# The finished tile transposed by VectorE instead of TensorE, in a kernel of attention and two feed-forward networks

### Which function is being tuned?

```python
# x: 12480 x 128; inducing: 32 x 128; both networks 128 -> 2048 -> 128; all fp32
def mab(q, kv):
    a = softmax(q @ kv.T / sqrt(128))
    return a @ kv
h = mab(inducing, x)
y = mab(x, h)
h1 = y @ w_in                                   # first network
y = (maximum(h1, 0) + alpha * minimum(h1, 0)) @ w_out
h2 = y @ w_in2                                  # second network
out = (h2 * cos(h2)) @ w_out2
```

### What does the change do?

The four TensorE transposes of the finished tile, the copy ahead of them (`y2_t`) and the copy behind them are taken out. VectorE transposes the tile from `y2_ps` into `out_stage` in 32x32 blocks, so that partition 32g + k holds, for each block b of 32 tokens, the channels 32g to 32g + 31 of token 32b + k. Four DMAs (one for each g) store it in pieces of 32 channels, 128 bytes. The factor 2 pi, which the copy `y2_t` applied, moves into the gate product. Since tokens must now stand in order in the columns, the copy to `a_t` reads its bank with a stride and writes in order.

```diff
-    out_tok = out.rearrange("(i q p j) c -> i q p (j c)", q=2, p=TB, j=J)
+    DB = TILE // 32
+    out_tok = out.rearrange("(i q b k) (g c) -> i q g k b c", q=2, b=DB, k=32, c=32)
-        y2_t = sb("y2_t", [128, TILE])
-        out_stage = sb("out_stage", [TB, 2, J * C])
+        out_stage = sb("out_stage", [128, 2, TILE])
 # sync engine
-                    sp.dma_start(out_tok[o.I + (o.q - o.slot) // 2, o.slot], out_stage[:, o.slot, :]
-                                 ).then_inc(stage_free[o.slot], 16)
+                    for g in range(C // 32):
+                        sp.dma_start(out_tok[o.I + (o.q - o.slot) // 2, o.slot, g],
+                                     out_stage[32 * g:32 * g + 32, o.slot].rearrange("k (b c) -> k b c", c=32)
+                                     ).then_inc(stage_free[o.slot], 16)
 # tensor engine
-                o = At(I, q - 2, p, 0)
-                if p == (6 if last_steps(I, q, 0) == NP else 4) and o.exists():
-                    pe.wait_ge(y2_sb, o.tile(1))
-                    for j in range(J):
-                        tr = pe.transpose(y2_ps[0:TB, j * C:(j + 1) * C], y2_t[:, j * TB:(j + 1) * TB], ident[:])
-                    tr.then_inc(y2_tr, 1)
 # scalar engine
-                if p == 4 and o.exists() and drain < 0:
-                    act.wait_ge(y2_tr, o.tile(1))
-                    act.wait_ge(stage_free[o.slot], 16 * (o.I + (o.q - o.slot) // 2 + 1))
-                    act.copy(out_stage[:, o.slot, :], y2_ps[0:TB, :]).then_inc(stage_set, 1)
-                if p == 3 and o.exists():
-                    act.wait_ge(y2_mm, o.pairs(1))
-                    wait(act, y2_tr, o.tile())
-                    act.activation(y2_t[:], y2_ps[:, 0:TILE], ACT.Copy, scale=TWO_PI).then_inc(y2_sb, 1)
 # vector engine
-                dve.tensor_copy(a_t[:, n.slot], at_bank(n)[:, 0:TILE]).then_inc(at_sb, 1)
+                dve.tensor_copy(a_t[:, n.slot].rearrange("k (p j) -> k p j", j=J),
+                                at_bank(n)[:, 0:TILE].rearrange("k (j p) -> k p j", j=J)).then_inc(at_sb, 1)
+                def channels_to_tokens():
+                    o = At(I, q - 2, p, 0)
+                    if o.exists():
+                        dve.wait_ge(y2_mm, o.tile(NP, NP))
+                        dve.wait_ge(stage_free[o.slot], 64 * (o.I + (o.q - o.slot) // 2 + 1))
+                        dve.transpose(out_stage[:, o.slot, :], y2_ps[:, 0:TILE]).then_inc(stage_set, 1)
+
+                if p == (6 if drain >= NP else 4):
+                    channels_to_tokens()
-                    dve.tensor_tensor(gate_of(e), u_banks(e), angle[:, e.ring], ALU.mult).then_inc(gate_set, 1)
+                    dve.scalar_tensor_tensor(out=gate_of(e), in0=u_banks(e), scalar=TWO_PI, in1=angle[:, e.ring],
+                                             op0=ALU.mult, op1=ALU.mult).then_inc(gate_set, 1)
-                if p == 3 and o.exists() and drain >= 0:
-                    dve.wait_ge(y2_tr, o.tile(1))
-                    dve.wait_ge(stage_free[o.slot], 16 * (o.I + (o.q - o.slot) // 2 + 1))
-                    dve.tensor_copy(out_stage[:, o.slot, :], y2_ps[0:TB, :]).then_inc(stage_set, 1)
```

More of the change, by code:

```diff
@@ L187, in attention_and_two_ffns @@
         gate_lo_half = sem("gate_lo_half")
-        y2_sb, y2_tr, stage_set = sem("y2_sb"), sem("y2_tr"), sem("stage_set")
+        stage_set = sem("stage_set")
         stage_free = [sem("stage_free0"), sem("stage_free1")]
@@ L311, in tile @@
                     sp.wait_ge(stage_set, o.tile(1))
-                    sp.dma_start(out_tok[o.I + (o.q - o.slot) // 2, o.slot], out_stage[:, o.slot, :]
-                                 ).then_inc(stage_free[o.slot], 16)
+                    for g in range(C // 32):
+                        sp.dma_start(out_tok[o.I + (o.q - o.slot) // 2, o.slot, g],
+                                     out_stage[32 * g:32 * g + 32, o.slot].rearrange("k (b c) -> k b c", c=32)
+                                     ).then_inc(stage_free[o.slot], 16)
             tiles(sp, tile)
             for s in stage_free:
-                sp.wait_ge(s, 16 + 16 * (NT // 2))
+                sp.wait_ge(s, 64 + 64 * (NT // 2))
         @block.tensor
@@ L667, in step @@
                     act.activation(halves_of(g)[0], gate_of(g), ACT.Copy).then_inc(gate_hi_set, 1)
-                o = At(I, q, p, LAG_D)
-                if p == 3 and o.exists():
-                    act.wait_ge(y2_mm, o.pairs(1))
-                    wait(act, y2_tr, o.tile())
-                    act.activation(y2_t[:], y2_ps[:, 0:TILE], ACT.Copy, scale=TWO_PI).then_inc(y2_sb, 1)
                 if drain < DRAIN:
@@ L899, in _ @@
             for k in range(2):
-                pool.memset(credit[:, k:k + 1], 0.0).then_inc(stage_free[k], 16)
+                pool.memset(credit[:, k:k + 1], 0.0).then_inc(stage_free[k], 64)
             def weights_of_a(n):
```

### What did one profiled run look like?

How to read it: one execution, slowest core, us unless ns; L and a number is a source line. 1 busy time by engine, 2 the same in 40 slices (tenths; PEclk the granted TensorE clock), 3 DMA queues, 4 the chain that set the end, 5 groups by cost and what they waited for, 6 DMA issues and landing times.

```text
span 1022.6 us, 14927 instructions
## 1 busy us (share of the span) xinstructions
PE 997.5 (98%) x4984; PEld 841.1 (82%) x4984; DVE 793.2 (78%) x821; ACT 830.5 (81%) x1008; POOL 519.5 (51%) x274
## 2 busy tenths in 40 slices
PE   8899999999999999999999999999999999999987
PEld 5457888888888888888888888888888888888865
DVE  5576977877787787778778777877877787787775
ACT  4466888888888888888888888888888888888875
POOL 0333555555555555555555555555555555554545
PEclk9899999999999999999999999999999999999999
DMA  9510000000000000000000000000000000000000
GB/s 224 154 42 1 1 10 10 2 10 11 1 10 10 10 0 10 10 0 10 10 10 0 10 10 0 10 10 10 0 10 10 0 10 10 10 0 10 11 10 10
DMA packets 7634, 17.34 MB, mean 17 GB/s; under 512 B 824, under 2 KB 856, under 8 KB 7096
## 3 DMA queue, kind: packets, MB, share of 16 engines
q1 hardware_dynamic: 7416, 16.98, 6.4%
q10 hardware_dynamic: 192, 0.02, 0.0%
HBM read 10.61 MB, written 6.39 MB: 17 GB/s over the span
## 4 chain that ended last, share of the span: by engine, by line
PE 90%; DMA 3%; DVE 2%; ACT 2%; POOL 2%; issue 1%; SPq 1%; ACTq 0%; DVEq 0%; POOLq 0%
PE y_ps L324 17%; PE y_ps L325 17%; PE y_ps L326 17%; PE t_ps L502 8%; PE u_ps L325 8%; PE u_ps L326 8%; PE u_ps L324 8%; DMA x_nat<-in_x 2%; PE y_ps L490 1%; PE y_ps L415 1%; POOL gate_lo L944 1%; PE y_ps L527 1%; DVE relu_lo L840 1%; POOL wi_lo L932 1%; DMA w_raw<-in_moe_w_out 1%
## 5 line engine op out<-in xcount | busy, mean ns | idle before, releaser
L944 POOL TENSOR_TENSOR gate_lo<-gate,gate_hi 128x960 fp32r<-128x960 f32 x207 | 468.2, 2262 | 428.8 <-ACT gate_hi L667 428.8
L873 DVE TENSOR_TENSOR gate<-u_ps,angle 128x960 f32<-128x960 f32 x205 | 236.9, 1156 | 99.0 <-ACT angle L636 98.7
L642 ACT ACTIVATE turns<-u_ps 128x960 int32<-128x960 f32 x206 | 200.3, 972 | 128.2 <-PE u_ps L326 128.2
L823 DVE SCALAR_TENSOR_TENSOR angle<-turns,u_ps 128x960 f32<-128x960 int32 x206 | 237.5, 1153 | 77.7 <-ACT turns L642 74.3
L840 DVE SCALAR_TENSOR_TENSOR relu_lo<-t_ps,relu_hi 128x960 fp32r<-128x960 f32 x204 | 234.9, 1151 | 6.6 <-ACT relu_hi L653 6.6
L667 ACT ACTIVATE gate_hi<-gate 128x960 fp32r<-128x960 f32 x207 | 208.8, 1008 | 1.7 <-PE y_ps L326 1.4
L636 ACT ACTIVATE angle<-angle 128x960 f32<-128x960 f32 x208 | 209.1, 1005 | 0.7 <-DVE angle L823 0.5
L653 ACT ACTIVATE relu_hi<-t_ps 128x960 fp32r<-128x960 f32 x204 | 197.9, 970 | 4.0 <-PE t_ps L502 4.0
L324 PE MATMUL y_ps<-gate_hi,wo_hi 128*128 128x480 f32 x414 | 157.5, 381 | 5.0 <-POOL gate_lo L944 4.3
L324 PE MATMUL y_ps<-relu_hi,wo_hi 128*128 128x480 f32 x418 | 158.8, 380 | 1.2 <-DVE relu_lo L840 1.1
L324 PE MATMUL u_ps<-y_hi,wi_hi 128*128 128x480 f32 x412 | 157.7, 383 | 1.6 <-DVE gate L873 1.6
(11 more groups left out here) (133 smaller groups left out, 906.4 us busy)
## 6 DMA issues: line engine op xcount, KB each, us to landing
out<-out_stage SPq DMA_DIRECT2D x26, 240.0 KB, 2.4
x_nat<-in_x SPq DMA_DIRECT2D x12, 480.0 KB, 15.4
wo<-in_moe_w_out SPq DMA_DIRECT2D x1, 1024.0 KB, 21.8
wi<-in_moe_w_in SPq DMA_DIRECT2D x1, 1024.0 KB, 22.2
w_raw<-in_moe_w_in SPq DMA_DIRECT2D x1, 1024.0 KB, 20.5
w_raw<-in_moe_w_out SPq DMA_DIRECT2D x1, 1024.0 KB, 5.1
x_nat<-in_x SPq DMA_DIRECT2D x2, 240.0 KB, 3.3
ind<-in_inducing ACTq DMA_DIRECT2D x1, 16.0 KB, 2.8
```

The lines of the kernel that those rows point to most:

```text
L642: act.activation(turns[:, c.ring], u_banks(c), ACT.Identity, bias=0.25).then_inc(turns_set, 1)
L823: dve.scalar_tensor_tensor(out=angle[:, c.ring], in0=turns[:, c.ring], scalar=0.25, in1=u_banks(c), op0=ALU.subtract, op1=ALU.subtract).th ...
L873: dve.tensor_tensor(gate_of(e), u_banks(e), angle[:, e.ring], ALU.mult).then_inc(gate_set, 1)
L944: pool.tensor_tensor(lo[:, 0:n], gate_of(g)[:, 0:n], hi[:, 0:n], ALU.subtract).then_inc(gate_lo_set, 1)
```

### What were the times without the change?

| | before |
|---|---|
| median of three runs | 1021.42 us |
| the profiled execution's own time | 1024.34 us |
| its span in the trace | 1022.6 us |
| granted TensorE clock, mean | 0.995 of full speed |
| TensorE busy | 997.5 us, 98% |
| VectorE busy | 793.2 us, 78% |
| ScalarE busy | 830.5 us, 81% |
| GpSimd busy | 519.5 us, 51% |

### What was expected?

TensorE, without a gap mid-kernel, was taken as the bound: 1021.4 us less 11.4 for the transposes plus 0.7 at the end gives 1010.7; predicted 1011 us, range 1006 to 1017, faster by over 0.5% at 0.86.

### Faster or slower?

Change in run time: -0.81%.

| | before | after |
|---|---|---|
| median, first timing | 1020.46 us (4 runs) | 1012.31 us (4 runs, 1011.25 to 1013.41) |
| ratio, first timing | | 0.9919, 95% interval [0.9895, 0.9944] |
| ratio, the same kernel timed again later | | 0.9886, interval [0.9849, 0.9924] |
| span of the profiled execution | 1022.6 us | 1010.0 us |
| TensorE busy, instructions | 997.5 us, 4984 | 984.2 us, 4880 |

The changed kernel is 8 us faster by the first timing and 11 us by the second. TensorE lost 104 instructions, four a tile.

The account below looks back on a forecast made before the run.

Parts of the forecast that it names:

- The price of the transposes: Mid-kernel, the step with four TensorE transposes lasts 4.78 us against 4.34: 0.44 us a tile, 11.4 us over 26 tiles.
- VectorE's transposition fits: Between gate product and next angle: takes 0.7 us, ends near 2.7 us into the step, 0.4 us before TensorE needs the bank.
- The strongest way to slower: VectorE's transposition runs at a fraction of the copy's rate; at 1.8 us, about 1036 us in all; slower given 0.06.
- ScalarE's copies: ScalarE loses two copies a tile (0.57 and 0.59 us), none awaited by TensorE; its sine no longer waits behind its copy.
- The strided copy and the added factor: Strided weights copy costs what it did (691 ns for 512 columns either way); gate product's added factor is free (1153 against 1156 ns).
- The end of the kernel: After the last tile: 1.3 us less by one 0.7 us pass, against four issues and 128-byte stores; end 0.7 us later.

### Why was the prediction right?

**Main cause.** TensorE has no gap in the middle of this kernel, and the change takes four transposes a tile out of its stream. The tile period below is the time from one tile to the next in the middle of the kernel. With four such transposes alone put back into the changed kernel (of a constant block, their result unused), it took 1021.60 us against 1010.50 for the changed one and 1021.86 for the kernel before: 11.1 of the 11.4 us gained, and the tile period went from 35.3 to 35.74 us (35.76 before). That trace shows no wait for the bank `y2_ps`, which the finished tile leaves and the next tile's first product is written to.

**The price of the transposes: right.** The forecast took it from the difference of two steps, 4.78 and 4.34 us, as 0.44 us a tile. The period fell by 0.447 us. The duration of one transpose in the records (272 ns, modelled and overlapped) would have given 1.09 us for four, more than twice as much. But the forecast counted 26 tiles, and the transposes of the last tile once more in the chain at the end; 25 tiles are right, 11.2 us for its 11.4.

**VectorE's transposition fits: right, with the same margin.** The forecast let it take 0.7 us and end 2.7 us into the step, 0.4 us before the bank is wanted. It took 0.67 us, ended at 2.56 us and left 0.47 us. With the transposition made twice, the second ended 0.1 us after the bank was wanted, a tile cost 0.25 us more, and the kernel took 1019.18 us. A statement of the Trainium skill bears on this: "Vector Engine (DVE) Microarchitecture Reference", section 3.8, says that the array that transposes 32x32 blocks is pipelined to one element per cycle and lane. The trace agrees: 673 ns for 480 columns, where a copy of the same shape takes 657. The strongest way to slower, a transposition at a fraction of that rate, did not come about.

**ScalarE's copies: right, and they weigh more than the forecast said.** The forecast said that TensorE waited for none of them. In the kernel before that is so. It also used, in another sentence, that the sine no longer stands behind a copy, and without this the change loses time. With both copies put back into the changed kernel, it took 1029.96 us, 8 us more than the kernel before: the first copy delays the sine, the sine VectorE's gate product, and this the transposition behind it, which then ended 0.5 us after TensorE wanted the bank. In the other direction, the kernel before with only TensorE's transposes left out had a period of 35.46 us, 0.30 of the 0.44 us gained; the last 0.14 us a tile needed the bank to be free sooner. So the price of the two copies depends on what stands around them: nothing to speak of with TensorE's transposes there (35.76 us a tile in the kernel before, 35.74 in the changed one with the transposes put back and no copies), 0.14 us a tile in the old scheme without the transposes, and 0.69 us a tile ahead of VectorE's transposition.

**The strided copy and the added factor: right.** The copy to `a_t` took 657 ns with and without a stride in its PSUM source, and the gate product 1156 ns with and without the factor.

**The end of the kernel: right in its first half, wrong in the second.** The chain from the last product's start to the finished `out_stage` shrank from 2.42 to 1.10 us, 1.3 us as forecast. For the stores the forecast added 2.0 us, although its own rows add up to 2.5: three more issues of 0.33 us, and a landing of 3.9 us (that of a small load) instead of 2.4. From the first issue to the end it measured 3.82 against 2.86 us, 1.0 more. So the end came 0.4 us earlier where 0.7 later was forecast. Two terms were mis-sized, in opposite directions. The landing in 128-byte pieces took 1.8 us, not 3.9, less than the wide store's 2.4. The issues took longer than four times 0.33 us: 1.92 us for the four. With one wide store in the changed kernel the end came 1.4 us sooner: 1.6 us less of issuing, against a landing of 2.0 us instead of 1.8. The Trainium skill's "DMA: Bandwidth & Descriptors", section Specifications, wants pieces of at least 512 bytes for full rate. The traces agree: from 160 to 900 us, at 7 GB/s in all three kernels, the DMA engines were busy for a share of 0.05 with the narrow stores, 0.03 in the kernel before and 0.02 with the changed kernel's one wide store. But 240 KB a tile with 71 us until its buffer is needed again has no need of the full rate, and the tile period was the same with wide stores (35.31 us).

**The whole.** The sum with the measured terms is 25 tiles times 0.447 us, 11.2 us, and 0.4 us at the end: 11.6 us. The forecast had 10.7. The first timing showed 8.2 us and the second 11.4. That the forecast lies between the two is in part luck, since its error of 1.1 us at the end is smaller than the spread of the executions. The two profiled executions differ by 12.6 us, 1.0 us more than the sum; a stretch at a lower clock near the end of the one of before, worth 1.3 us, accounts for it. Its windows of 2 us from 995 us on, and then the changed kernel from 947 to 1003 us:

```profile
core 0: us, PE busy (x) PEld busy (x) DVE busy (x) ACT busy (x) POOL busy (x), PEclk, DMA share, GB/s
995.00:997.00 2.00, 1.12 (x5) 1.00 (x6) 1.61 (x2) 2.00 (x4) 1.60 (x1) 1.00 0.26 81
997.00:999.00 2.00, 1.66 (x6) 1.15 (x5) 1.19 (x2) 2.00 (x4) 1.60 (x2) 0.68 0.02 4
999.00:1001.00 2.00, 2.00 (x6) 1.65 (x6) 1.90 (x3) 1.09 (x2) 1.30 (x1) 0.50 0.00 0
1001.00:1003.00 2.00, 2.00 (x10) 1.71 (x10) 0.67 (x1) 1.43 (x2) 1.28 (x1) 0.97 0.00 0
```
```profile
947.00:1003.00 56.00, 48.95 (x216) 39.31 (x215) 44.46 (x41) 45.49 (x51) 33.22 (x16) 1.00 0.06 10
```

After TensorE had been partly idle (1.12 us busy of 2.00), the granted clock fell to 0.50 of full speed, the 1.2 GHz level, and came back by about 1001 us; seven products stood 0.40 us apart there instead of 0.22, 1.3 us lost. In that execution of the changed kernel it stayed at 1.00, the 2.4 GHz level, in that stretch. This is no gain of the change: in the trace of its later timing the clock fell too, to 0.81 and then 0.50 in the windows from 982 to 986 us, after TensorE had stood idle for 2.00 us. Much of the spread between executions lies ahead of the first tile, where kernels that do the same work up to there differed by 5.7 us (82.3 to 88.0 us), and the slower executions of the kernel before are those with the lower mean clock. What makes them differ was not tried.

### What carries over to other kernels?

Where TensorE has no gap, price its instructions by the lengths of steps with and without them, not by their recorded durations, and move to another engine what that engine can do in its idle time. Before moving, place the new instruction in that engine's order: it must end before its buffer is wanted, counting what stands ahead of it, and an instruction of a third engine can push it over. Compare tile periods when a difference of 1% lies within the spread of whole executions.

### What did the runs show of the hardware that was not expected?

- A product that TensorE starts after a short hole is followed by the next after 0.32 instead of 0.22 us (in the run with two transpositions, 531.28 to 531.60): each such hole cost some 0.1 us more than its length. At 0.15 us of lateness the cost was 0.25 us. In the kernel before without its transposes a product that was 0.01 us late cost 0.12 us in the same way (524.32 to 524.65). The three runs with a product held up by the bank show it in each of 22 tiles, with 0.29 to 0.33 us to the next product.
- Four fp32 transposes of 128x120 in a dense stream cost 0.43 to 0.45 us together, 0.11 us each.
- Four stores of 60 KB in pieces of 128 bytes took SyncE 1.92 us to issue, about 0.5 us from one to the next (an estimate: 1.92 less 0.33, over three), against 0.33 us for one store of 240 KB in pieces of 1920 bytes.
